# Attention stage: small tasks of VectorE, GpSimd and ScalarE put at other places among the blocks

**Trace summary.** The page is one execution under the profiler, slowest core; times in us unless marked ns, Lnnn a source line. Parts: engine busy times, 40 slices in busy tenths (PEclk is TensorE's granted clock), DMA queues, the critical chain, the costliest instruction groups (busy, mean ns, idle before and its releaser), DMA issues.

```text
span 803.2 us, 13556 instructions
## 1 busy us (share of the span) xinstructions
PE 770.7 (96%) x4337; PEld 671.6 (84%) x4337; DVE 565.9 (70%) x1055; ACT 488.1 (61%) x973; POOL 335.6 (42%) x352
## 2 busy tenths in 40 slices
PE   3799999999999999999999999989999999999997
PEld 1676666676676999999999999989988998998996
DVE  3888988988985753433433355568888888888886
ACT  3777877877774433433433443367777776776774
POOL 2556546645653940000000146654544554444543
PEclk9999999999999999999999999999999999999999
DMA  7657456646622410000000034300001001001001
GB/s 185 139 153 183 117 136 171 151 110 173 129 54 68 119 53 1 1 1 0 0 0 0 20 111 131 105 27 1 1 1 40 0 1 39 0 0 39 0 0 39
DMA packets 24465, 50.26 MB, mean 63 GB/s; under 512 B 3952, under 2 KB 6000, under 8 KB 24432
## 3 DMA queue, kind: packets, MB, share of 16 engines
q1 hardware_dynamic: 24400, 49.81, 23.7%
q10 hardware_dynamic: 32, 0.05, 0.0%
HBM read 26.25 MB, written 3.15 MB: 37 GB/s over the span
## 4 chain that ended last, share of the span: by engine, by line
PE 52%; DVE 24%; ACT 10%; issue 9%; POOL 2%; DMA 2%; DVEq 1%; ACTq 0%; POOLq 0%
PE bank_s L1095 16%; DVE el_q L882 9%; PE bank_t L1052 8%; PE bank_o L1052 8%; PE bank_o L992 6%; PE bank_t L974 6%; PE bank_s L950 6%; DVE el_q L875 4%; DVE el_p L878 4%; ACT el_r L632 4%; ACT el_r L634 4%; DVE neg_max L720 1%; DMA q_op<-q_hi 1%; DVE probsT L740 1%; POOL el_q L420 1%
## 5 line engine op out<-in xcount | busy, mean ns | idle before, releaser
L353 POOL TENSOR_SCALAR probs<-probs,row_inv 128x768 f32<-128x768 f32 x96 | 93.3, 972 | 111.4 <-DVE row_inv L733 111.4
L400 POOL TENSOR_TENSOR win_lo<-stage,win_hi 128x512 fp32r<-128x512 f32 x16 | 21.3, 1331 | 191.8 <-DVE win_hi L832 191.8
L494 ACT ACTIVATE probs<-bank_s,neg_max 128x768 f32<-128x768 f32 x96 | 86.1, 899 | 20.1 <-DVE neg_max L720 19.8
L720 DVE TENSOR_REDUCE neg_max<-bank_s 128x1 f32<-128x768 f32 x96 | 91.4, 952 | 8.4 <-PE bank_s L950 6.9
L974 PEld LDWEIGHTS bank_t<-ident,probs 128*128 128x128 f32 x576 | 65.3, 141 | 37.6 <-POOL probs L353 14.9
L974 PE MATMUL bank_t<-ident,probs 128*128 128x128 f32 x576 | 86.6, 279 | 9.2 <-DVE probsT L740 8.0
L426 POOL TENSOR_TENSOR g_lo<-el_q,g_hi 128x384 fp32r<-128x384 f32 x64 | 65.2, 1019 | 68.5 <-ACT g_hi L623 68.5
L420 POOL TENSOR_TENSOR el_q<-el_a,el_v 128x384 f32<-128x384 f32 x64 | 65.6, 1025 | 65.3 <-ACT el_v L613 65.3
L882 DVE SCALAR_TENSOR_TENSOR el_q<-el_q,el_p 128x384 f32<-128x384 f32 x64 | 81.9, 1280 | 7.5 <-DVE el_p L878 0.9
L1052 PE MATMUL bank_t<-x_hi,win_lo 128*128 (+1 forms) x256 | 86.3, 337 | 0.0
L1052 PE MATMUL bank_t<-x_hi,win_hi 128*128 (+1 forms) x256 | 86.3, 337 | 0.0
(11 more groups left out here) (110 smaller groups left out, 1707.2 us busy)
## 6 DMA issues: line engine op xcount, KB each, us to landing
stage<-in_w SPq DMA_DIRECT2D x32, 256.0 KB, 2.9
stage<-in_m SPq DMA_DIRECT2D x32, 256.0 KB, 2.6
k_op<-k_hi SPq DMA_DIRECT2D x32, 192.0 KB, 3.0
q_op<-q_hi SPq DMA_DIRECT2D x16, 384.0 KB, 4.4
raw_q<-in_qT SPq DMA_DIRECT2D x8, 384.0 KB, 3.2
raw_k<-in_kT SPq DMA_DIRECT2D x8, 384.0 KB, 4.0
k_op<-k_lo SPq DMA_DIRECT2D x16, 192.0 KB, 5.0
q_op<-q_lo SPq DMA_DIRECT2D x16, 192.0 KB, 5.0
```

Source lines behind the costliest of these rows:

```text
L353: pool.tensor_scalar(probs[:, t % 4], probs[:, t % 4], row_inv[:, t % 4:t % 4 + 1], 1.0, ALU.mult, ALU.mult).then_inc(normed, 1)
L494: act.activation(probs[:, t % 4].rearrange("p (i n) -> p i n", i=2), bank_s[:, 2 * (t % 2):2 * (t % 2) + 2, 0:HALF], ACT.Exp, bias=neg_max ...
L720: dve.tensor_reduce(neg_max[:, t % 4:t % 4 + 1], bank_s[:, 2 * (t % 2):2 * (t % 2) + 2, 0:HALF], mybir.AxisListType.XY, ALU.max, negate=Tr ...
```

**Timings so far.**

| what | value |
|---|---|
| median of three runs | 805.37 us (803.58 to 806.67) |
| the profiled execution's own time | 805.02 us |
| its span | 803.2 us |
| TensorE busy, share of the span | 770.7 us, 96% |
| VectorE, ScalarE, GpSimd busy | 70%, 61%, 42% |
| TensorE's idle time ahead of its transposes (L974), 63.8 to 237.6 us | 4.5 us, of which 4.4 ended by VectorE's copies (L740) |
| the two `mask_rows` of a pair (L487), one pass | 1.36 us |
| raw_k, from issue to landing, median | 4.0 us |

**Reference program.**

```python
# B, H, S, D = 2, 8, 768, 64; 16 clusters
q_assign = np.argmax(np.einsum('bhsd,hcd->bhsc', q_n, c_n), axis=-1)
k_assign = np.argmax(np.einsum('bhsd,hcd->bhsc', k_n, c_n), axis=-1)
mask = q_assign[:, :, :, None] == k_assign[:, :, None, :]
scores = np.where(mask, scale * np.matmul(q, k.transpose(0, 1, 3, 2)), -1e9)
attn = np.exp(scores - np.max(scores, axis=-1, keepdims=True))
attn = attn / (np.sum(attn, axis=-1, keepdims=True) + 1e-9)
x = np.matmul(attn, v)            # then heads side by side: 1536 x 512
h = x @ w_in;  g = softplus(h);   x = g @ w_out      # first MLP
h = x @ w_in2; g = P(h) / (Q(h) + 1e-6); y = g @ w_out2   # second MLP
```

**Change tried.** In VectorE's blocks all parts of `find_cluster` stand ahead of the block's second copy of transposed probabilities; parts 3 and 4 move to block 3, and `low_q` from block 3 to 4. ScalarE makes the masks in block 4 in place of 3, behind its last `context_hi`, and `high_piece` of the second weight piece in block 3 in place of 5. GpSimd's small tasks stand between the two scalings of a block, and its second low piece in block 5. TensorE transposes the one-hots in block 4 in place of 3, and there ahead of the product with v.

```diff
--- before.py
+++ after.py
@@ -371,13 +371,13 @@
 
             def att_block(g, i, ahead=True):
                 scale_probs(g, 2 * i)
-                scale_probs(g, 2 * i + 1)
                 if ahead and i == 1:
                     set_centroids(g + 2)
                 if ahead and i == 2:
                     low_k(g + 1)
-                if i in (3, 4):
-                    low_of_piece(2 * g + i - 3, i - 3)
+                if i in (3, 5):
+                    low_of_piece(2 * g + i // 5, i // 5)
+                scale_probs(g, 2 * i + 1)
 
             set_centroids(0)
             low_k(0)
@@ -516,8 +516,6 @@
                 one, two = 2 * i - LAG, 2 * i - LAG + 1
                 if not first and i == 2:
                     context_hi(g - 1, 0, 0)
-                if i == 5:
-                    high_piece(2 * g + 1, 1, g + 1)
                 if not (first and one < 0):
                     copy_turned(g, one)
                 exps(g, 2 * i)
@@ -536,11 +534,13 @@
                     high_k(g + 1)
                 if ahead and i == 2:
                     high_q(g + 1)
-                if ahead and i == 3:
+                if i == 3:
+                    high_piece(2 * g + 1, 1, g + 1)
+                if not first and i == 4:
+                    context_hi(g - 1, 1, 1)
+                if ahead and i == 4:
                     mask_rows(g + 1, 0)
                     mask_rows(g + 1, 1)
-                if not first and i == 4:
-                    context_hi(g - 1, 1, 1)
 
             high_k(0)
             high_q(0)
@@ -761,21 +761,19 @@
                 if ahead and i == 0:
                     find_cluster(g + 1, 0)
                 if ahead and i == 1:
+                    find_cluster(g + 1, 1)
                     find_cluster(g + 1, 2)
+                if ahead and i == 3:
+                    find_cluster(g + 1, 3)
+                    find_cluster(g + 1, 4)
                 if not first and i in (2, 5):
                     context_lo(g - 1, i // 5, 0)
                     context_lo(g - 1, i // 5, 1)
-                if ahead and i == 3:
+                if ahead and i == 4:
                     low_q(g + 1, 0)
                     low_q(g + 1, 1)
                 if not (first and two < 0):
                     copy_turned(g, two)
-                if ahead and i == 0:
-                    find_cluster(g + 1, 1)
-                if ahead and i == 1:
-                    find_cluster(g + 1, 3)
-                if ahead and i == 2:
-                    find_cluster(g + 1, 4)
 
             low_q(0, 0)
             low_q(0, 1)
@@ -1002,6 +1000,8 @@
                     scores(g, 2 * i + 1)
                 if not (first and one < 0) and (scoring or one < 0):
                     turn(g, one)
+                if ahead and i == 4:
+                    turn_clusters(g + 1)
                 if ahead and i == 0:
                     cluster_scores(g + 1)
                 if not (first and i < VFIRST):
@@ -1009,8 +1009,6 @@
                     values(g if i >= VFIRST else g - 1, third // 3, third % 3, ahead)
                 if ahead and i == 0:
                     turn_scores(g + 1)
-                if ahead and i == 3:
-                    turn_clusters(g + 1)
                 if not (first and two < 0) and (scoring or two < 0):
                     turn(g, two)
```

**Outcome.** Run time went up by 0.69%.

The kernel after takes 810.38 us (median of 4 runs, 809.2 to 811.73), the kernel before beside it 804.48 us: a ratio of 1.0069, with a 95% interval of 1.005 to 1.0087. It is slower by 5.9 us. The profiled execution of after took 809.2 us, its span is 807.4 us.

A forecast was written before the change was run, and what follows sets the result against it. TensorE was taken as the limit, busy nearly throughout attention, with only small waits for VectorE's copies to win: 805.4 - 10.5 + 11.7, or about 806.5 us, with 798 to 815 us to hold it 8 times in 10.

The forecast's parts named there:

- a gain of 10.5 us: Attention stage, VectorE's new order: up to 7 x 1.5 = 10.5 us won back from TensorE's waits for copies.
- a loss of 11.7 us: What goes one block later: new mask waits and late raw load, 7 x 0.9 + 6 x 0.9 = 11.7 us.
- The late raw load: Raw k, queued behind the later masks, has 3.4 us of slack and comes about 0.9 us late for the cluster scores.
- The wait for the masks: Block 5: masks end about 2.8 us in, TensorE wants its product with v at 2.2 us: 0.6 us a pair.
- a way to slower: Low part of q keeps its wait in its new block; with the late raw load holding more back, 814 us.
- the masks' late landing: The placed masks land some 0.3 us after the next pair's second score product wants them.
- the gain of 1.5 us a pair in seven pairs: TensorE's excess waiting for VectorE's copies, put at 1.5 us a pair over the seven pairs that prepare a successor.
- 0.97 us, read from block 4: TensorE's loss in a block of 5.28 us against 4.31 us without a wait, beside VectorE's low part of q.
- a late one-hot task: VectorE's late one-hot task was said to cost the neighbouring block about 0.5 us more.

**Why the prediction was right, and where it was not.**

The forecast was 806.5 us, no change that counts, with a range of 798 to 815 us; measured were 810.4 us, inside the range, but slower by 0.69%, just beyond the 0.5% within which it would have been the same. The forecast weighed a gain of 10.5 us against a loss of 11.7 us. The loss was nearly right: blocks 5 and 0 lost 1.96 us in each of six pairs, 11.8 us. The gain came out at about 7 us. The two leave some 5 us; by the medians the kernel is 5.9 us slower, where 1.1 us had been forecast.

- **The main cause of the slowdown is the move of the masks one block later.** SyncE's queue issues the raw q and k of the pair after next, and a weight piece, behind the transfers of the masks. With the masks made later, raw_k was issued 4.65 us after a block's start in place of 0.88 us ahead of it, and TensorE stood about 1 us a pair before the cluster scores. With the new order inside the blocks but the masks and q's low part in their old blocks the kernel took 798.35 us, a ratio to before of 0.9934; with the masks alone moved on top of that, 813.25 us, a ratio of 1.0097, and there the queue stood 5.7 us for the masks alone, with q's low part long issued. The Trainium skill ("DMA: Bandwidth & Descriptors", the section on the anatomy of one DMA) says that any wait on a semaphore happens on the issuing sequencer ahead of dispatch, not in the DMA engines. The trace agrees: the transfers behind the masks were not issued until the masks were done.
- **The late raw load was foreseen, and its size nearly right.** The prediction put it at 0.9 us a pair, from 3.4 us of slack and a shift of a block or more; measured were 0.87 to 1.18 us in five pairs, and block 0 grew by 1.11 us.
- **That it was a wait with others close behind it was not foreseen.** With raw q and k loaded a whole pair ahead, the wait for raw_k was gone, but the kernel still took 806.29 us (1.0038): ScalarE then waited 7.2 us in four pairs for the weight piece behind them in the queue, 3.84 us of it in a single pair, where the kernel before had no such wait. The same buffers in the kernel before changed nothing that can be told (0.9989, interval 0.9975 to 1.0003), so that most of the 0.3% which they won is put down to the wait.
- **The wait for the masks was foreseen, but it is not the whole of block 5's loss.** The masks were put at 2.8 us after block 5's start, against TensorE's wish to begin its product with v at 2.2 us; they ended at 2.76 us and the product began at 2.82 us. Only 0.16 us of that stand in the trace as a wait for the masks, because the transposes ahead of the product were held up too: q's low part, one block later, now delays VectorE's copy there, which the forecast had named as a way to slower but left out of its sum. Block 5 grew by 0.85 us, where 0.9 us had been put down for the wait and the masks' late landing together. Either move alone would have brought most of it: block 5 took 4.88 us with the masks alone late and 4.95 us with the low part alone late, against 4.31 us. So that this term came out near is in part luck.
- **The step that failed is the gain of 1.5 us a pair in seven pairs.** It was added up from 0.97 us, read from block 4 (5.28 against 4.31 us), and about 0.5 us for a late one-hot task, put down without a row. Blocks 3 and 4 gained only 1.00 us together in the six steady pairs and 0.92 us in the first, about 7 us in place of 10.5 us. Block 3 gave its part, 0.44 us. Block 4 gave 0.56 us: with q's low part gone from it and nothing put in its place it took 4.32 us, 0.95 us less than before, so that what was read from it did come; in the kernel after it took 4.71 us, since the transposes of the one-hots, moved into it from block 3, stand there for 0.49 us between the other transposes and the product. The prediction charged nothing for them, and block 3 gave nothing back for losing them: with them in their old place and the one-hot tasks ahead of the copies it took 4.89 us, in the kernel after 4.88 us. VectorE's first copy for block 3 ends 4.5 us after the block's start in both, and TensorE either fills the time before it with these transposes or waits. The transposes were not moved alone, so that their 0.4 us is read from these kernels and the trace.
- **The gain that is there needs none of the moves to a later block.** Tasks ahead of the second copy, and GpSimd's low part of k between its two scalings, make blocks 3 and 4 shorter by 0.72 us a pair and the kernel by 0.66%. The two were not tried apart.

**What to carry to other kernels.**

When a small task moves to a later block, follow not only its readers but everything that stands behind it in an in-order queue of transfers: here two transfers of 48 KB, held back by a late mask, held back loads of 384 KB each, whose slack of 3.4 us was smaller than a block. Taking away the first late arrival then shows the next one, so find what holds the queue. An instruction that TensorE ran while it would have waited anyway is not free at a new place: the transposes of the one-hots left nothing behind in block 3 and cost about 0.4 us in block 4. A change of two kinds (order inside a block, and which block) is worth taking apart: one half was worth -0.66%, the other more than ate it.

**What the runs showed of the hardware that was not expected.**

The low part of q, two operations of VectorE on 128x384, took 1.95 us in the kernel before and 1.67 us where GpSimd's low part of k had been put between its scalings (a mean of 1016 and 872 ns for one operation). What GpSimd did beside it, first in the kernel before:

```profile
149.88 1.83 POOL L349 TENSOR_TENSOR k_lo<-raw_k,k_hi 128x768 fp32r<-128x768 f32 x1
...
150.64 1.95 DVE L689 SCALAR_TENSOR_TENSOR q_lo<-raw_q,q_hi 128x384 fp32r<-128x384 f32 x2
```

and with the low part of k moved:

```profile
146.78 1.28 POOL L353 TENSOR_SCALAR probs<-probs,row_inv 128x768 f32<-128x768 f32 x1 [0.70 <-DVE row_inv L733]
...
146.79 1.67 DVE L689 SCALAR_TENSOR_TENSOR q_lo<-raw_q,q_hi 128x384 fp32r<-128x384 f32 x2
```

In the first, VectorE's first operation took 1.49 us and the second 0.55 us; in the second it was the other way round, 0.57 and 1.17 us. Each time the long one ended 0.4 us after GpSimd's instruction beside it (152.13 against 151.71 us, 148.46 against 148.06 us), and GpSimd's scaling took 1.28 us in place of its median of 0.9 us. The Trainium skill ("SBUF — State Buffer", section Terms) says that VectorE and GpSimd share a pair of ports that one of them holds for a full instruction while the other is blocked. The traces agree in that in both the long operation outlasted GpSimd's instruction; which operations take the shared ports was not tried by itself. Block 4 is 0.29 us shorter in the second kernel, about what the low part of q gained.

A late queue can also cost far more in a single pair: with the masks late, block 0 of the first of the six pairs took 9.15 us in the kernel with VectorE's old order and 10.93 us in that with the new one, against medians of 6.97 and 6.92 us. Why it is that pair was not tried.
